# GpSimd waits with unit 1's leaf products until unit 0's q has been through its last level

**Profiler page.** One profiled execution on the slowest core, in us unless ns is written; L12 is line 12 of the kernel. 1 busy time (PEld: TensorE's weight loads), 2 busy tenths in 40 slices (PEclk: granted clock), 3 DMA queues, 4 the chain that ended last, 5 costly groups with the idle time before them and its releaser, 6 DMA issues.

```text
span 954.0 us, 23987 instructions
## 1 busy us (share of the span) xinstructions
PE 909.0 (95%) x10536; PEld 844.5 (89%) x10536; DVE 527.3 (55%) x956; ACT 392.8 (41%) x766; POOL 148.2 (16%) x151
## 2 busy tenths in 40 slices
PE   0679799999999999999999999999999999999998
PEld 0669699999999999999999999998888888888887
DVE  6655688866867767767767764464212221312222
ACT  1323365555544644645544544574222222222212
POOL 2320403403403404305205100000000000000000
PEclk9969899999999999999999999999999999999999
DMA  9930570160160250250340200512010102000000
GB/s 269 238 110 34 171 106 3 26 127 2 27 126 2 51 102 2 61 92 2 80 73 2 52 3 1 190 68 92 1 67 1 66 1 67 1 34 1 34 1 33
DMA packets 115831, 57.64 MB, mean 60 GB/s; under 512 B 92432, under 2 KB 111120, under 8 KB 115216
## 3 DMA queue, kind: packets, MB, share of 16 engines
q1 hardware_dynamic: 115728, 56.11, 24.6%
HBM read 45.09 MB, written 11.01 MB: 59 GB/s over the span
## 4 chain that ended last, share of the span: by engine, by line
PE 92%; DVE 5%; DMA 1%; issue 1%; ACT 1%; SPq 0%; DVEq 0%; ACTq 0%
PE bank L1076 17%; PE bank L1078 15%; PE bank L1077 15%; PE bank L1314 10%; PE bank L1313 10%; PE bank L1312 10%; PE bank L1014 4%; PE bank L1025 2%; PE bank L1051 2%; PE bank L1057 1%; PE bank L1038 1%; PE bank L983 1%; PE bank L988 1%; DMA first_q<-in_q_dram 1%; PE bank L993 1%; PE bank L1071 1%
## 5 line engine op out<-in xcount | busy, mean ns | idle before, releaser
L1282 DVE TENSOR_TENSOR product<-bank,a_copy 128x512 f32<-128x512 f32 x48 | 33.2, 692 | 221.1 <-PE bank L1314 221.1
L1076 PE MATMUL bank<-x_hi,w_in_hi 128*128 128x384 f32 x384 | 135.5, 353 | 0.5 <-DVE x_lo L897 0.5
L1076 PE MATMUL bank<-g_hi,w_out_hi 128*128 128x384 f32 x384 | 133.7, 348 | 0.3 <-DVE g_lo L908 0.3
L1078 PE MATMUL bank<-x_hi,w_in_lo 128*128 128x384 f32 x384 | 129.2, 337 | 0.0
L1077 PE MATMUL bank<-x_lo,w_in_hi 128*128 128x384 f32 x384 | 129.1, 336 | 0.0
L1078 PE MATMUL bank<-g_hi,w_out_lo 128*128 128x384 f32 x384 | 128.8, 335 | 0.0
L1077 PE MATMUL bank<-g_lo,w_out_hi 128*128 128x384 f32 x384 | 128.6, 335 | 0.0
L654 ACT ACTIVATE g_hi<-gated 128x384 fp32r<-128x384 f32 x128 | 67.2, 525 | 128.2 <-DVE gated L903 128.1
L1314 PE MATMUL bank<-y_hi,w_lo 128*128 128x512 f32 x288 | 112.8, 392 | 0.0
L1313 PE MATMUL bank<-y_lo,w_hi 128*128 128x512 f32 x288 | 112.7, 391 | 0.0
L1312 PE MATMUL bank<-y_hi,w_hi 128*128 128x512 f32 x288 | 112.0, 389 | 0.0
(11 more groups left out here) (113 smaller groups left out, 1697.5 us busy)
## 6 DMA issues: line engine op xcount, KB each, us to landing
v_leaf<-in_v_dram SPq DMA_DIRECT2D x8, 576.0 KB, 6.3
v_rows<-in_v_dram SPq DMA_DIRECT2D x64, 72.0 KB, 2.7
middle<-middle_out SPq DMA_DIRECT2D x8, 576.0 KB, 3.3
w_rows<-in_moe_w_dram SPq DMA_DIRECT2D x8, 512.0 KB, 10.4
f_leaf<-in_f_logit_dram SPq DMA_DIRECT2D x28, 144.0 KB, 3.9
k_leaf<-in_k_dram SPq DMA_DIRECT2D x28, 144.0 KB, 4.6
q_leaf<-in_q_dram SPq DMA_DIRECT2D x28, 144.0 KB, 4.4
out_dram<-out_rows SPq DMA_DIRECT2D x5, 768.0 KB, 4.0
```

Of the source, the lines that this page charges most:

```text
L1076: nc.tensor.matmul(o, w[0], b[0], start=first, stop=False)
L1078: return nc.tensor.matmul(o, w[1], b[0], start=False, stop=last_)
```

**Old kernel.**

| | before |
|---|---|
| median of 3 runs | 956.05 us |
| lowest, highest | 955.44, 956.9 us |
| the profiled execution, its time | 955.9 us |
| its span | 954.0 us |
| mean granted TensorE clock | 0.983 |
| TensorE busy | 909.0 us, 95% |
| VectorE busy | 527.3 us, 55% |
| ScalarE busy | 392.8 us, 41% |
| GpSimd busy | 148.2 us, 16% |

**Computes.**

```python
f = 1 / (1 + exp(-f_logit))
for t in range(S):                                   # per batch and head
    state = f[t][:, None] * state + outer(k[t], v[t])
    y[t] = q[t] @ state
x = y, heads side by side                            # 3072 x 384
h = x @ w_in                                         # 384 -> 2048
g = where(h >= 1, h, where(h <= -1, 0, (h + 1) ** 2 / 4))
x = g @ w_out                                        # 2048 -> 384
out = ((x @ w1) * (x @ w2)) @ w3 @ w_last            # 384 -> 1024 -> 1024 -> 384
```

**Modification.** For unit 1 alone, GpSimd waits once more before its four products of q and k: until unit 0's four `q_next` steps on VectorE have ended. No instruction that computes is added or taken away.

```diff
                     wait(pool, "q_in", u, 16 * LEAF)
                     wait(pool, "k_in", u, 16 * LEAF)
                     wait(pool, "leaf_tr", u - 1, KD)
+                    if u == STAGED:
+                        wait(pool, "q_next", u - 1, LEVELS)
                     for j in range(LEAF):
                         nc.gpsimd.tensor_tensor(yl[:, j], qj[:, j], kj[:, j], ALU.mult)\
                             .then_inc(sems["score0"], 1)
```

**Estimate beforehand.** TensorE was taken to wait for VectorE's chain up to unit 0's third q_next. Shortening it by 1.39 us, with clock cases weighed 0.25, 0.4 and 0.35, gave 956.05 less about 2 us: 954.1 us, range 950.9 to 956.2.

**After the run.** The kernel needs nearly the same time, 0.26% less.

| | before | after |
|---|---|---|
| median | 955.22 us (16 runs) | 952.71 us (16 runs) |
| lowest, highest | 953.67, 957.96 us | 950.9, 956.49 us |
| ratio, 95% interval | | 0.9974 (0.9962 to 0.9985) |
| profiled execution, its span | 955.9, 954.0 us | 953.3, 951.3 us |
| mean granted clock | 0.983 | 0.986 |

The change made the kernel faster by about 2.5 us. The 955.22 us of 16 runs stand for the kernel before from here on; the three runs ahead of the prediction had a median of 956.05 us.

A forecast was written before the change was run, and what follows sets the result against it.

The forecast's parts named there:

- the direct term: TensorE's wait before unit 0's last level: low part and third q_next shorten by 0.60 + 0.79 = 1.39 us.
- nothing waits for the moved products: Behind the fourth q_next, the products' 5.21 us fill VectorE's idle 5.09 us; its first step needing them comes later.
- The idle time of VectorE they were to fill: VectorE's hole after the fourth q_next ends at 71.91 us, put at 5.09 us for products needing 5.21 us.
- the open term: When TensorE's clock returns from 0.50, granted from 58.7 to 75.6 us; decides whether 0.7, 1.4 or 3 to 5 us stay.
- the third case: Shorter idle time brings TensorE's clock back clearly earlier: 3 to 5 us gained in all, weighed at 0.35.
- The prediction's price: Low clock on TensorE after its idle time: each 3.4 us avoided gives 1.7 us more.
- the step of 3.4 us: Unit of low TensorE clock avoided if it returns clearly earlier, each worth 1.7 us more.
- the cases of 1.4 and of 3 to 5 us: TensorE's clock back as much earlier as the work (1.4 us, weight 0.4), or clearly earlier (3 to 5 us, 0.35).

**Why the prediction was right.**

It forecast 954.1 us (950.9 to 956.2); the kernel took 952.71 us, 0.9974 of before. The gain was forecast at about 2 us and measured at 2.5 us; the rest of the distance is the kernel before, which took 955.22 us over 16 runs where the three runs that the forecast started from had 956.05 us.

**The main cause is a collision taken off the path.** GpSimd's four products of q and k, which read two operands from SBUF, ran beside two VectorE steps that also have both operands in SBUF and that TensorE waits for. The change moved the products behind those steps. The low part of a weight piece fell from 1.83 to 1.22 us and the scaling of q ahead of the last level from 1.74 to 0.95 us, and TensorE's wait from 6.45 to 5.14 us. With the products left out altogether the wait was 5.05 us and the ratio 0.997, within the interval of the change's; with the added wait kept but met early, so that the products stayed where they were, the wait was 6.45 us and the ratio 0.9995. With GpSimd busy in the old place with memsets, which read nothing, both steps kept their short time. So the collision is the cause, and neither the extra wait nor what the new place has to offer is.

**The size of the direct term was right.** The prediction took 0.60 + 0.79 = 1.39 us from the durations of the same two forms with and without GpSimd beside them; 1.31 us were measured. With TensorE kept busy through the wait in both kernels, so that the clock stood at 1.00 from 58 to 76 us in both, the change was worth 1.7 us by the medians of 11 and 6 runs, and 1.5 us up to the last level in the two profiles.

**That nothing waits for the moved products was right.** The prediction put them into a stretch in which VectorE has nothing to do, ahead of its first step that needs them. They run from 71.89 to 75.83 us and VectorE's first use comes at 79.21 us. The idle time of VectorE they were to fill was itself shorter than thought, 1.69 instead of 5.09 us, as TensorE's work came sooner at the higher clock (in a second profile, in which the clock stayed low, it was 5.00 us). This cost nothing: the low part beside them reads one operand from PSUM and took 1.29 us as before, and the twelve state steps behind it 2.44 against 2.43 us. The products, alone at last, took 3.94 us and not 5.21; the prediction had counted their delayed length.

**The clock was rightly called the open term, and it is no fixed part of the gain.** The prediction weighed 0.7, 1.4 and 3 to 5 us, by when TensorE's clock would come back to 2.4 GHz after the idle time: at the same moment as before, as much earlier as the work, or clearly earlier. The first profile after the change showed the third case: clock back at about 67 instead of 76 us, so that behind the start of the last level it was low for about 4 us and not 13, and 3.9 us less for the same matmuls. The prediction's price, half a microsecond for each microsecond of low clock avoided, fits this. No row shows the step of 3.4 us from which it built the 3 to 5 us; what the rows show is this one case, 1.4 us up to the last level and 3.9 us behind it. That was not all kept: that execution had come into the stretch 1.7 us later, and ended 2.7 us ahead. But a second profile of the same kernel, with the same wait of 5.1 us, had the clock low to about 75 us and took 955.4 instead of 953.3 us. So 2 us between two runs of one kernel go with the clock. Of the 2.5 us of the first comparison 1.3 us are the shorter wait; that the other 1 us or so hangs on how often the clock comes back early is what is left over, not a measurement. A second comparison gave 0.9989 (0.9973 to 1.0004), so the 2.5 us are in part luck. The two comparisons together have 28 runs of the changed kernel with a mean of 953.4 us and 40 of the kernel before with 955.3 us, 1.9 us apart: the 2 us of the forecast, which stood between the cases of 1.4 and of 3 to 5 us. Over 954.5 us lie 25 of these 40 runs before and 7 of the 28 after (2 of 16 and 5 of 12 in the two comparisons). This suggests that the shorter wait also lets the clock come back early more often, and does not show it: with the weight piece moved behind the third scaling of q as well, the wait fell to 3.9 us, and the ratio was 0.9983 (0.997 to 0.9996), no better. What decides it in a single run stays open.

**Which of the two that meet is delayed, the prediction left out, and the rows of the single instructions show an order.** These are the third and the fourth product before the change, each read from the timeline by itself:

```profile
58.91 1.01 POOL L531 TENSOR_TENSOR y_leaf<-q_leaf,k_leaf 96x384 f32<-96x384 f32 x1
59.87 1.99 POOL L531 TENSOR_TENSOR y_leaf<-q_leaf,k_leaf 96x384 f32<-96x384 f32 x1
```

The low part began at 59.17 us, while the third product ran: the product kept its 1.01 us and the low part took 1.83. The fourth product began within the low part and took 1.99 us. The scaling of q began at 60.93 us, within that product, and took 1.74 us. With eight copies in the products' old place, a copy that began at 61.38 us, 0.08 us after the low part, took 1.51 instead of 0.5 us and the low part kept its 1.22 us. With the products started one scaling of q earlier than in the change, a scaling of k and a product began within 0.01 us of each other (64.39 and 64.38 us), the product behind one that ran to about 64.4 us: the scaling kept its 0.95 us and the product took 1.82. So in these rows the one that was at work first keeps its length and the later one is stretched. This is read from rows; no run turned the order of one pair round.

**What stays open.** With the products one scaling of q earlier, the wait was as short as with the change (5.05 us) and the ratio 0.9987 (0.9975 to 1.0), above the 0.997 of the kernel without them; its one profile doesn't say why. Whether a second operand on GpSimd's side makes the delay longer was not separated from the length and the moment of its instructions.

**What to carry to other kernels.**

Before giving an engine with slack its work as early as possible, look at what runs beside it: compare one form's duration in the rows where GpSimd is busy with those where it is still, and move the GpSimd work that reads SBUF away from the VectorE steps that another engine waits for. In this kernel GpSimd work that only wrote, and a VectorE step with an operand in PSUM, needed no such care. Where TensorE has idle stretches, judge an edit of 1 to 2 us by many runs or with the clock held in both kernels, as one profile can show it doubled or hidden.

**What the runs showed of the hardware that was not expected.**

- Twelve memsets on GpSimd beside two VectorE steps with both operands in SBUF cost them nothing (1.21 and 0.95 us); eight copies cost one of them 0.30 us; four products cost both, 0.60 and 0.79 us.
- Of two that meet, the instruction at work first kept its length: a product took 1.99 us and a copy 1.51 us (1.0 and 0.5 us alone) when begun within the low part, and the low part 1.83 us (1.22 alone) when begun within a product.
- Whether spare matmuls held TensorE's clock hung on when they began. Begun as the idle time began, 34 of them took 6.14 us and the clock stayed at 1.00. Begun 2.9 us later, 32 of them met the clock at 0.50, took 8.54 us, and the kernel became slower (1.0026).
- One kernel, unchanged and with the same wait, differs by 2 us with the moment at which the clock comes back. The Trainium skill, TensorE: Matmul & The Clock Gate, section "What's actually happening", puts it as "the default state is throttled, and activity releases the throttle"; the rows agree, with 0.50 after TensorE's idle time and 1.00 only after it had been at work again, about 4 us in one execution and about 12.5 us in another. Ahead of TensorE's first work the clock column says little: there it reads 1.00, yet the first turn of w3, at 16.39 us, took 1.94 us for the eight matmuls that took 1.04 us at 75.73 us.
